# Gated attention, greedy expert choice and two MLPs: the search joined, weight splits spread, state decay on ScalarE

### Which function is being tuned?

```python
for t in range(S):                      # B, H, S, D = 4, 8, 768, 48
    state = alpha[:, :, t, :, None] * state + einsum('bhd,bhe->bhde', k[:, :, t], v[:, :, t])
    y[:, :, t] = einsum('bhd,bhde->bhe', q[:, :, t], state)
x = y.transpose(0, 2, 1, 3).reshape(B * S, H * D)        # 3072 tokens x 384
logits = x @ w_gate                                      # 8 experts, capacity 384
for idx in argsort(-logits.flatten()):                   # greedy, best pair first
    tok, e = idx // E, idx % E
    if assigned[tok] >= 0 or counts[e] >= cap: continue
    assigned[tok] = e; counts[e] += 1
for e in range(E):
    x2[assigned == e] = maximum(x[assigned == e] @ w1[e], 0) @ w2[e]     # hidden width 1024
out = maximum(x2 @ w_in, 0) ** 2 @ w_out                                 # hidden width 2048
```

### What does the change do?

Three things are changed.

The attention's state decay goes from one POOL multiply (128x448 with a broadcast factor) to four ACT instructions that scale 112 columns each. DVE waits for the state of two chunks before in its scan, since ACT now reads the scan's result.

The 12 pieces of fixed weights are split at chunks 2, 3, 5, 7, 8, 10, 12, 14, 15, 17, 19 and 21. Before, pieces 0 to 5 were split in the six chunks of the last batch and 6 to 11 after the attention. The loops over the batches are unrolled on all engines.

In the search the roles of the count's operands are swapped: the compare's result is now the stationary 128x128 operand and the 8 experts move, so that the counts of the candidates lie on partitions. The answer comes back by one matmul and one reduction, the candidates are made ahead of it and the rise is subtracted inside the compare. The compare is cut 16 and 8 tiles, not 12 and 12. One exchange of each round with PE falls away (19 in place of 20), and some instructions move behind the one that PE waits for. The tile `hot` doubles as `ge` and is cleared once by POOL near the start; `tie` has its own tile, and eight small POOL memsets fill `gap_of`.

```diff
-    HANDS = STEPS * 2 + 4
+    HANDS = STEPS * 2 + 3
+    FIRST = NT * 2 // 3
-    for h, place in enumerate((5, 8, 13, 26)):
+    for h, place in enumerate((5, 11, 24)):
...
+        FIX_AT = {2 + n * (NT - 5) // (PC_FIX - 1): n for n in range(PC_FIX)}
         def fixed_at(b, c):
-            return c if isinstance(b, int) and b == B - 1 else None
+            return FIX_AT.get(b * NC + c)
... # POOL
-            def next_state(b, c):
-                need(pool, s_t, b * KV + c + 1)
-                need(pool, s_y, b * NC + c)
-                gp.tensor_tensor(state[:, (c + 1) % 2], state_t[:],
-                                 by_pair(rest[:, (c + 1) % 2])[:, :, 0:1].to_broadcast([R, NP, R]), ALU.mult
-                                 ).then_inc(s_state, 1)
+            gp.memset(hot[:], 0.0).then_inc(s_cst, 1)
+            for t in range(STEPS):
+                gp.memset(gap_of[:, t:t + 1], GAPS[t]).then_inc(s_cst, 1)
-            for n in range(NC, PC_FIX):
-                low_fixed(n)
... # ACT
+            def next_state(b, c):
+                need(act, s_t, b * KV + c + 1)
+                need(act, s_y, b * NC + c)
+                need(act, s_rest, b * NC + c + 2)
+                for p in range(NP):
+                    last = sc.mul(state[:, (c + 1) % 2, p], state_t[:, p], rest[:, (c + 1) % 2, p * G:p * G + 1])
+                last.then_inc(s_state, 1)
             def attention(b, first):
...
                     if c > 0 or not first:
                         rows(b, c - 1)
+                    if c < KV:
+                        next_state(b, c)
                     if fixed_at(b, c) is not None:
                         high_fixed(fixed_at(b, c))
-            for n in range(NC, PC_FIX):
-                high_fixed(n)
... # DVE
                 need(dve, s_k, b * NC + c)
+                need(dve, s_state, b * KV + max(c - 2, 0))
...
             def compare(t):
-                for tiles, signal in ((slice(0, NT // 2), s_part), (slice(NT // 2, NT), s_dve)):
-                    V.tensor_tensor(ge[:, tiles, 0:cands], val[:, tiles].unsqueeze(2).to_broadcast([P, NT // 2, cands]),
-                                    cand[:, 0:cands].unsqueeze(1).to_broadcast([P, NT // 2, cands]), ALU.is_ge
-                                    ).then_inc(signal, 1)
+                for tiles, signal in ((slice(0, FIRST), s_part), (slice(FIRST, NT), s_dve)):
+                    if t % HALF_STEPS == 0:
+                        V.tensor_tensor(ge[:, tiles, 0:cands], of_token, of_cand, ALU.is_ge).then_inc(signal, 1)
+                    else:
+                        V.scalar_tensor_tensor(ge[:, tiles, 0:cands], of_token, rise[:], of_cand,
+                                               ALU.subtract, ALU.is_ge).then_inc(signal, 1)
... # answer
-                    V.tensor_scalar(meets[:, 0:CANDS[t]], count_ps[0:E, 0:CANDS[t]], room[:], GAPS[t],
-                                    ALU.is_ge, ALU.mult).then_inc(s_dve, 1)
+                    V.scalar_tensor_tensor(meets[:], count_ps[:, 0:E], over[:, half:half + 1], room[:],
+                                           ALU.add, ALU.is_ge).then_inc(s_dve, 1)
-                    then(r, V.tensor_scalar(hits[:, 0:CANDS[t]], route_ps[:, 0:CANDS[t]], GAPS[t], 0.0, ALU.min, ALU.add,
-                                            accum_out=rise[:]))
+                    then(r, V.tensor_reduce(rise[:], route_ps[:, 0:E], AX.X, ALU.max))
-                        then(r, V.tensor_scalar(cand[:, 0:cands], next_cand[:, 0:cands], rise[:], None, ALU.add))
... # PE
-                        last = T.matmul(count_ps[0:E, 0:cands], best[:, c, :], ge[:, c, 0:cands],
+                        last = T.matmul(count_ps[:, 0:E], ge[:, c, :], best[:, c, :],
                                         start=(c == 0), stop=(c == NT - 1))
-                    last = T.matmul(route_ps[:, 0:cands], ones[0:E, :], meets[:, 0:cands], start=True, stop=True)
+                    last = T.matmul(route_ps[:, 0:E], gap_of[:, t:t + 1].to_broadcast([P, P]), meets[:], start=True, stop=True)
-                elif h == 2 * STEPS + 1:
-                    last = T.matmul(route_ps[:, 0:E], ones[0:E, :], full_diag[:], start=True, stop=True)
```

More of the change, by code:

```diff
@@ L144, in gla_greedy_moe_ffn_kernel @@
         cand = sb("cand", [P, NJ], fp32)
-        ge = sb("ge", [P, NT, NJ], bf16)
-        hits = sb("hits", [P, NJ], fp32)
-        next_cand = sb("next_cand", [P, NJ], fp32)
+        gap_of = sb("gap_of", [P, STEPS], bf16)
+        over = sb("over", [P, 2], fp32)
         rise = sb("rise", [P, 1], fp32)
[L149 to L152, removed]
+        meets = sb("meets", [P, E], bf16)
+        room = sb("room", [P, E], fp32)
         full_all = sb("full_all", [P, E], fp32)
         gone_e = sb("gone_e", [P, E], fp32)
-        mine = sb("mine", [P, NT], fp32)
         mine_b = sb("mine_b", [P, NT], bf16)
@@ L163, in gla_greedy_moe_ffn_kernel @@
         hot = sb("hot", [P, NT, P], bf16)
-        tie = hot[:, 0:2 * NT * E // P, :].rearrange("p a b -> p (a b)").bitcast(i32)
+        ge = hot
+        tie = sb("tie", [P, NT * E], i32)
         pay = sb("pay", [P, NT, TB, 2], bf16)
@@ L309, in piece_with @@
             return 2 * (((m + 1) * DM - 1) // PIECE) + which
+        FIX_AT = {2 + n * (NT - 5) // (PC_FIX - 1): n for n in range(PC_FIX)}
         def fixed_at(b, c):
-            return c if isinstance(b, int) and b == B - 1 else None
-        assert PC_FIX >= NC + SLOTS and PC_FIX % SLOTS == 0 and PC_EXP % SLOTS == 0 and PC_EXP == 6
+            return FIX_AT.get(b * NC + c)
+        assert len(FIX_AT) == PC_FIX and PC_FIX % SLOTS == 0 and PC_EXP % SLOTS == 0 and PC_EXP == 6
         block = ctx.enter_context(nc.Block())
@@ L365, in turn @@
                     store_rows(b, c)
-                    n = fixed_at(b, c)
-                    if n is not None:
+                    n = fixed_at(b, c - 1) if c else fixed_at(b - 1, NC - 1)
+                    if n is not None and n + SLOTS < PC_FIX:
                         load_fixed(n + SLOTS)
-            turn(0)
             for n in range(SLOTS):
                 load_fixed(n)
-            with sp.Fori(1, B - 1) as b:
+            for b in range(B):
                 turn(b)
-            turn(B - 1)
-            for n in range(NC + SLOTS, PC_FIX):
-                load_fixed(n)
             def load_expert(r):
@@ L464, in _ @@
             scale_q(0, 0)
-            gp.iota(tie, [[-P * E, NT], [-1, E]], base=N * E, channel_multiplier=-E).then_inc(s_cst, 1)
+            gp.memset(hot[:], 0.0).then_inc(s_cst, 1)
+            gp.iota(tie[:], [[-P * E, NT], [-1, E]], base=N * E, channel_multiplier=-E).then_inc(s_cst, 1)
             for dst, pattern, mult in ((slot_no, [[1, P]], 0), (part_no, [[1, 1]], 1), (tile_no, [[1, NT], [0, TB]], 0),
@@ L469, in _ @@
                         allow_small_or_imprecise_dtypes=True).then_inc(s_cst, 1)
[L470 to L475, removed]
+            for t in range(STEPS):
+                gp.memset(gap_of[:, t:t + 1], GAPS[t]).then_inc(s_cst, 1)
+            for b in range(B):
+                attention(b, b == B - 1)
             for i in range(2):
                 pool.wait_ge(s_store[i], 16 * NT // 2)
-            for n in range(NC, PC_FIX):
-                low_fixed(n)
             def fetch(r, blocks):
@@ L558, in _ @@
                 sc.copy(k_sb[32:64, c], k_sb[32:64, NC - 1]).then_inc(s_gap_k, 1)
[L559 to L562, removed]
+            for b in range(B):
+                attention(b, b == 0)
             columns(NT - 1)
             rows(B - 1, NC - 1)
-            act.wait_ge(s_logit, NT)
-            for n in range(NC, PC_FIX):
-                high_fixed(n)
             def high_piece(r, n):
@@ L684, in _ @@
             dve.wait_ge(s_cst, CST0 + 8)
[L685 to L690, removed]
+            for b in range(B):
+                attention(b, b == B - 1)
+            OWN0 = 7
             dve.wait_ge(s_logit, NT)
-            dve.wait_ge(s_cst, CST0 + 15)
+            dve.wait_ge(s_cst, CST0 + 24)
             flat = key_hi[:].rearrange("p t e -> p (t e)")
@@ L708, in _ @@
             dve.wait_ge(s_own, 6)
-            V.tensor_tensor(int_b, int_a, tie, ALU.bitwise_or).then_inc(s_own, 1)
-            dve.wait_ge(s_own, 7)
-            V.tensor_copy(key_lo[:].rearrange("p t e -> p (t e)"), int_b)
+            V.tensor_tensor(key_lo[:].rearrange("p t e -> p (t e)"), int_a, tie[:], ALU.add)
             V.memset(given[:], 0.0)
+            for half in range(2):
+                V.tensor_scalar(over[:, half:half + 1], part_no[:], float(CANDS[half * HALF_STEPS]), -TOP, ALU.is_ge, ALU.mult)
             V.memset(room[:], float(CAP)).then_inc(s_own, 1)
             dve.wait_ge(s_own, OWN0)
-            OWN = 49
+            OWN = 44
             def per_token(x, n):
@@ L730, in then, with candidates @@
                 need(dve, s_own, r * OWN + OWN0 + own[0])
-            def candidates(t, to):
+            def candidates(t):
```

(66 more changed lines are left out.)

4 lines of the change are left out of this document (removed).

### Where does the old version spend its time?

One profiled execution on the slowest core, in us unless ns is written; L12 is line 12 of the kernel. 1 busy time (PEld: TensorE's weight loads), 2 busy tenths in 40 slices (PEclk: granted clock), 3 DMA queues, 4 the chain that ended last, 5 costly groups with the idle time before them and its releaser, 6 DMA issues.

```text
span 910.4 us, 18812 instructions
## 1 busy us (share of the span) xinstructions
PE 833.1 (92%) x6640; PEld 781.2 (86%) x6640; DVE 584.5 (64%) x1256; ACT 286.6 (31%) x525; POOL 338.1 (37%) x290
## 2 busy tenths in 40 slices
PE   5999985325999999999999999999999999999995
PEld 4999974214989999999999999999988999999995
DVE  7999997877567657765766576657665852543210
ACT  2222334003134413432252225222612261353332
POOL 8888798301024203520251025112511350342233
PEclk9999998556999999999999999999999999999999
DMA  7786634112003200410130023002300230130000
GB/s 187 210 259 206 186 111 131 34 69 96 1 1 113 79 0 17 127 46 0 68 96 26 0 69 95 26 0 69 95 26 0 69 113 10 35 131 27 1 1 26
DMA packets 28293, 65.05 MB, mean 71 GB/s; under 512 B 5216, under 2 KB 11360, under 8 KB 28256
## 3 DMA queue, kind: packets, MB, share of 16 engines
q1 hardware_dynamic: 25184, 55.12, 19.8%
q0 software_dynamic: 3072, 9.44, 3.2%
HBM read 55.10 MB, written 9.44 MB: 71 GB/s over the span
## 4 chain that ended last, share of the span: by engine, by line
PE 86%; DVE 7%; POOL 3%; issue 2%; DMA 1%; ACT 0%; SPq 0%; DVEq 0%
PE bank L1035 17%; PE bank L1037 15%; PE bank L1036 15%; PE bank L1112 8%; PE bank L1113 7%; PE bank L1114 7%; PE bank L995 5%; PE bank L946 2%; PE bank L976 2%; PE bank L958 2%; PE bank L933 2%; DVE ge L742 1%; PE bank L966 1%; PE bank L1045 1%; PE bank L1018 1%
## 5 line engine op out<-in xcount | busy, mean ns | idle before, releaser
L497 POOL TENSOR_TENSOR h_lo<-sq_h,h_hi 128x384 fp32r<-128x384 f32 x128 | 141.1, 1102 | 457.5 <-ACT h_hi L600 457.5
L873 DVE SCALAR_TENSOR_TENSOR sq_h<-bank,relu_h 128x384 f32<-128x384 f32 x128 | 71.2, 556 | 126.7 <-ACT relu_h L595 121.9
L1035 PE MATMUL bank<-x_hi,wi_hi 128*128 128x384 f32 x384 | 132.4, 345 | 0.4 <-DVE x_lo L867 0.4
L1112 PE MATMUL bank<-wo_hi,h_hi 128*128 128x384 f32 x384 | 132.6, 345 | 0.0
L1037 PE MATMUL bank<-x_hi,wi_lo 128*128 128x384 f32 x384 | 129.6, 337 | 0.0
L1036 PE MATMUL bank<-x_lo,wi_hi 128*128 128x384 f32 x384 | 129.3, 337 | 0.0
L1113 PE MATMUL bank<-wo_lo,h_hi 128*128 128x384 f32 x384 | 129.1, 336 | 0.0
L1114 PE MATMUL bank<-wo_hi,h_lo 128*128 128x384 f32 x384 | 128.9, 336 | 0.0
L600 ACT CAST h_hi<-sq_h 128x384 fp32r<-128x384 f32 x128 | 66.0, 516 | 150.5 <-DVE sq_h L873 150.5
L595 ACT ACTIVATE relu_h<-bank 128x384 f32<-128x384 f32 x128 | 62.7, 490 | 98.2 <-PE bank L1037 98.2
L587 ACT ACTIVATE h_hi<-bank 128x384 fp32r<-128x384 f32 x64 | 31.6, 493 | 171.0 <-PE bank L1037 171.0
(11 more groups left out here) (163 smaller groups left out, 1657.8 us busy)
## 6 DMA issues: line engine op xcount, KB each, us to landing
raw<-in_w SPq DMA_DIRECT2D x48, 512.0 KB, 4.0
a_sb<-in_alpha SPq DMA_DIRECT2D x48, 96.8 KB, 2.6
k_sb<-in_k SPq DMA_DIRECT2D x48, 96.0 KB, 2.3
q_sb<-in_q SPq DMA_DIRECT2D x48, 96.0 KB, 2.4
v_sb<-in_v SPq DMA_DIRECT2D x24, 192.0 KB, 2.9
x_rows<-x_row SPq DMA_DIRECT2D x24, 192.0 KB, 2.5
raw<-in_w_in SPq DMA_DIRECT2D x6, 512.0 KB, 4.7
raw<-in_w_out SPq DMA_DIRECT2D x6, 512.0 KB, 3.8
```

What stands on the lines that cost most here:

```text
L497: gp.tensor_tensor(h_lo[:, (FB1 + m) % NB, :], sq_h[:, m % 2, :], h_hi[:, (FB1 + m) % NB, :].bitcast(fp32), ALU.subtract).then_inc(s_sqlo, 1)
L873: V.scalar_tensor_tensor(sq_h[:, m % 2, :], h_ps[(DB + FB1 + m) % NB][:, 0:CAP], 0.0, relu_h[:, m % 2, :], ALU.max, ALU.mult).then_inc(s_f ...
L1035: T.matmul(ps, w_hi, m_hi_, start=start, stop=False)
L1112: T.matmul(ps, h_hi[:, o, toks], wo_hi[:, cols], start=(m == 0), stop=False)
```

### How fast was the old version?

| what | value |
|---|---|
| device time, median of 3 | 912.53 us (911.85 to 913.26) |
| the profiled execution: time, span | 912.13 us, 910.4 us |
| PE busy in the span | 833.1 us (92%) |
| DVE, ACT, POOL busy in the span | 584.5, 286.6, 338.1 us |
| PE busy in 30 to 60, 60 to 90, 90 to 120 us | 30.00, 30.00, 29.24 us |
| DVE, POOL busy in 60 to 90 us | 28.35, 24.96 us |
| DVE, POOL busy in 120 to 135 us | 14.71, 15.00 us |
| PE busy in 150 to 210 us (four stretches of 15 us) | 0.53, 5.68, 6.22, 1.54 us |
| PE busy in 240 to 320, 320 to 404, 404 to 488 us | 80.00, 84.00, 84.00 us |

### What was predicted before the run?

Each of three stages has its own limit: attention PE, with POOL full in the last batches; search slowed by POOL's splits; MLPs PE. 6 - 2 + 20 + 5 = 29 us less gives 884 us, range 873 to 894.

### Faster or slower?

Change in run time: -1.4%.

The changed kernel takes 900.78 us (896.82 to 902.57, four runs), the kernel before 912.89 us beside it. The ratio is 0.9863, 95% interval 0.9827 to 0.9898: 12 us faster. The forecast was 884 us with a range of 873 to 894; the direction is right, the gain is less than half of the 29 us expected.

A forecast was written before the change was run, and what follows sets the result against it.

The forecast's parts named there:

- POOL's average load: Attention, last two batches: with state on ACT and splits beside every second chunk, POOL loads as in steady batches; 6 us back.
- ACT "has room": Attention: ACT was taken to have room for the state decay moved from POOL; no cost of its own was put on it.
- The start: Attention: clearing the large tile on POOL near the start delays the second chunk; 2 us held against the gain.
- The forecast's way to the slower side: Attention: splits or ACT's queue hold up DVE and PE; 2 us lost on 18 chunks, about 926 us; chance of slower 0.03.
- Search: First search: splits gone about 11 us, shorter steps 7 us, dropped exchange and reordering 2 us; sum 20 us less.
- the 11 us forecast: First search: without POOL's splits the compare pair falls from 3.95 to 1.81 us and five wide DVE instructions shrink likewise.
- The steps: First search, eight steps: last count left with 8 tiles, answer one short reduction; about 0.9 us a step, 7 us.
- The dropped exchange: First search: the dropped exchange and the reordering behind it give 2 us.
- MLPs: PE limits to the end; counts fall from 0.85 to 0.66 us; six served searches and seven dropped exchanges give 5 us.

### Why was the prediction half right?

**The time.** Forecast 884 us, measured 900.8. The search and the MLPs gained 33 us, 8 us more than forecast, and the attention lost 22 us where 4 us of gain were forecast. With the new search alone, both changes of the attention undone, the kernel took 890.0 us. So the gain is the search's, and the attention's two changes cost it about 11 us on balance. That the kernel came out clearly faster at all is in part luck: with the 25 us that were forecast for search and MLPs, the 22 us lost would have left 3.

**The step that failed: POOL's average load.** The forecast said that with the state on ACT and a split beside every second chunk POOL carries about as much as in the steady batches, and took 6 us back. POOL's load was indeed no higher (16.5 to 19.2 us in each 30 us from 30 to 120 us; 24.96 before). But what a split costs is not its share of POOL's load. From chunk 5 to chunk 17 the changed kernel needed 79.3 us, the one with the new search alone 64.6. The cause is POOL's subtraction: with the subtractions left out (ACT writing a plain copy instead) and ACT's cast put ahead of the state, these chunks took 69.2 us and the kernel 888.1. With only the cast put ahead they took 80.2 us and the kernel 900.4, and the last output came 14 us later.

How the subtraction costs that much was read in two kernels. In the changed one it stands in the chain, 2.4 to 2.7 us long, with the next chunk's k behind it, for which DVE waits; and DVE's second decay scan beside the two took 2.99 us, against 2.10 in a chunk without a split. With the cast put ahead, DVE's first decay scan took 2.7 to 3.4 us when it started in the first 0.8 us of POOL's subtraction of 2.36 us, and 1.23 us alone, and a chunk with such a scan took 7.0 us or more in place of 5.6. DVE was busy 28.35 of 30 us in the steady batches of before, so it had some 0.3 us a chunk to absorb it, and the engines run only one chunk ahead, so what is lost in one chunk is hardly made up in the next; this last is argued from the program, not tested. The forecast had used this very effect in the search, where it read a compare pair of 3.95 us beside POOL against 1.81 without it, and had not carried it to the attention. The Trainium skill, "SBUF — State Buffer", section "Who interferes with whom", states the rule: a DVE instruction with two inputs in SBUF contends with a GpSimd instruction that reads SBUF, and the port pair that they share is locked exclusively. The trace agrees: the scan that started at 62.36 us ended 1.08 us after POOL's subtraction had ended.

**ACT "has room": true of its busy time, not of the wait.** A new wait makes DVE's scan for the first chunk of a batch ask for the last state of the batch before. With the state on ACT and no split in the first 18 chunks, chunks 5, 11 and 17 took 6.3 us in place of 4.4; asked for one state less, chunk 5 took 4.9. All that the state on ACT cost by chunk 17 in that kernel is 7.5 us, of which these waits are 5.7.

**The start: 2 us held against clearing a tile, 10 us lost mostly to something else.** The output of chunk 1 came 0.5 to 1.3 us later than before in all seven kernels that clear the tile (0.8 in the changed one); no run left the clearing out. But the three first pieces are now loaded ahead of the first stores, and a store of rows that took 3.8 us at the median in the first 60 us before took 6.85 us here; ACT stood 5.32 us for it:

```profile
36.85 0.48 ACT L521 COPY x_row<-bank 128x384 f32<-128x384 f32 x1 [5.32 <-DMA x_rows<-x_row]
```

PE, busy 6.52 of the 10 us from 30 to 40 us, was then at its lower clock level of 1.2 GHz (granted clock 0.50 from 40 to 50 us). The 16 score matmuls of a chunk took 2.01 us in place of 1.09, here and again at chunks 12 and 18, where PE had been waiting too (busy 2.88 of 5 us from 85 to 90 us, 2.83 from 130 to 135):

```profile
47.76 2.01 PE bank L932 x16
...
93.07 2.01 PE bank L932 x16
...
134.13 2.01 PE bank L932 x16
```

By chunk 5 the kernel was 10.5 us behind; some 2 us of that are the wait for the state (chunk 5 took 6.3 us with it and without splits, 4.4 without either). With loads and splits after the first batch and that wait relaxed, chunk 5 came at 45.7 us in place of 54.9, and a stall came at chunk 6 instead, because the first piece was then wanted too soon.

**How it adds up.** At chunk 17 the changed kernel is 24.4 us behind the one with the new search alone. Put down by differences of kernels: 2.2 us go with the order on ACT (134.2 against 132.0), 9.3 with POOL's subtractions (132.0 against 122.7; 11 from chunk 6 on), 7.5 with the state on ACT (117.3 against 109.8). The rest, 5.4, lies between the kernel without subtractions and the one with the splits late (122.7 against 117.3). All of it arises by chunk 5 (53.5 against 47.4); from there to chunk 17 the two take 69.2 and 69.8 us. So it goes with the early loads and casts; of the later ones no cost shows. The early loads were not put back by themselves. In the last batch the changed kernel wins 4 us back, with two splits to make there in place of six.

The forecast's way to the slower side, DVE and PE held up beside the splits, is what happened: from chunk 6 to 17 the changed kernel took 6.6 us a chunk, the pace that it named. Its price of 2 us a chunk does not follow from that pace, which is 1.2 us over the steady 5.4 and would have given some 22 us and not 36; and the kernel still came out faster because the MLPs gave 15 us more than forecast.

**Search: right mechanism, size too large (20 forecast, 13 measured).** The opening, from the logits to the first compare, fell from 14.5 to 4.8 us, and the first compare pair from 3.95 to 1.8: the 11 us forecast for leaving POOL's splits out are there. With the splits put back after the attention, and the new search kept, the two were 13.9 and 3.96 us again. The steps gave about 4 us, not 7: a 63-candidate step fell from 3.92 to 3.17 us and a 31-candidate step only from 2.70 to 2.42. In those the count of all 24 tiles stayed on the path (0.81 us, before 0.95), so cutting the compare 16 to 8 brought nothing there. The dropped exchange gave 0.7 us in place of 2. And the gather took 3.5 us more from the ready indices to the first transposes (11.3 against 7.8). POOL's three issuing instructions took 4.7 us in place of 3.1, and the last piece of transfer in the chain 7.0 in place of 4.8. It took 6.7 to 7.0 us in all five kernels with the splits spread over the attention, 4.7 to 4.9 in the three with them late. Why is not settled.

**MLPs: the mis-sized term (5 forecast, 20 measured).** The forecast compared the spans of 24 matmuls, 0.85 with 0.66 us, and took the 31-candidate counts and the replies for free. What a service costs PE is its start-to-start time among its neighbours. There a count cost 1.05 us with 8 stationary columns and 63 moving, and 0.70 with 128 stationary columns and 8 moving; the 31-candidate count fell from 0.88 to 0.70, a reply from 0.33 to 0.13. With the exchange that fell away that is 4.1 us a round, and the rounds became 3.4 us shorter, 88.0 to 84.6. The Trainium skill, "TensorEngine Tiling (Array Packing)", section "Key Properties", says that a change of tiling mode drains the array. That would fit the gap of 0.1 us ahead of the 8-column and 8-row forms, which the full ones do not have; behind them the step was longer by no more than 0.03 us. But no run shows that these forms change the mode, or separates the form from the number of moving columns.

### What carries over to other kernels?

Before work is moved beside a busy stage, look up in the trace what the neighbour's instructions take with and without it: an engine's average load does not show that a 2.4 us POOL subtraction makes a DVE scan of 1.2 us last 2.7 or more. Move the background work to an engine whose instructions do not stretch the critical one, or to a stage where that one has slack, and load its data earlier than one chunk ahead of its first use, which here left ACT standing for 5.13 us. For small matmuls served between large ones, count from the start of the last neighbour ahead to the second behind, not the span of the small ones.

### What was not expected of the hardware?

- Removing POOL's wait for ACT (28.4 to 9.4 us) changed the time by nothing (900.8 and 900.4 us): the same subtractions then overlapped another scan and stretched it from 1.23 to 2.7 us and more.
- Going from 128x128 stationary operands to an 8-column or 8-row one cost PE about 0.1 us ahead of the small matmul; with full ones the step was the plain 0.18.
- Eight moving columns against a full 128x128 bf16 stationary operand: 24 of them took 0.60 us on the chain inside the MLPs, less than the 0.69 us of 31 columns against 8.
- The store of 192 KB behind three loads of 512 KB took 6.85 us, against a median of 3.8 us for such stores in the kernel before.
